# The first layer's expert weights split into float16 halves by four shorter VectorE instructions in place of one

## The diff under test

The high half of w1 and both low halves are each written by four instructions over a quarter of the columns: 512 elements for w1 and 528 for w2. Only the last of the four signals the semaphore. ScalarE's instructions stay as they are.

```diff
+            def pieces(q):
+                n = w_cols[q] // 4
+                return [slice(j * n, (j + 1) * n) for j in range(4)]
+
             def weight_high(i):
                 dve.wait_ge(sm["w_scale"], i + 1)
                 dve.wait_ge(sm["w_sumsq"], 2 * i + 2)
                 place_free(dve, i)
-                v.tensor_scalar(part(i, 0)[:, 0, :], staged(i)[0][:, 0:w_cols[0]], wsc[:, i % 2, 1, 0:1], None,
-                                ALU.mult).then_inc(sm["w_hi0"], 1)
+                for piece in pieces(0):
+                    last = v.tensor_scalar(part(i, 0)[:, 0, piece], staged(i)[0][:, piece], wsc[:, i % 2, 1, 0:1], None, ALU.mult)
+                last.then_inc(sm["w_hi0"], 1)

             def weight_low(i, q):
                 dve.wait_ge(sm[f"w_hi{q}"], i + 1)
-                v.scalar_tensor_tensor(part(i, q)[:, 1, :], staged(i)[q][:, 0:w_cols[q]], wsc[:, i % 2, 1, q:q + 1],
-                                       part(i, q)[:, 0, :], ALU.mult, ALU.subtract).then_inc(sm["w_lo"], 1)
+                for piece in pieces(q):
+                    last = v.scalar_tensor_tensor(part(i, q)[:, 1, piece], staged(i)[q][:, piece], wsc[:, i % 2, 1, q:q + 1],
+                                                  part(i, q)[:, 0, piece], ALU.mult, ALU.subtract)
+                last.then_inc(sm["w_lo"], 1)
```

## What the kernel has to compute

```python
X = np.fft.fft(x, axis=1)              # x: 8 x 3072 x 256
X = np.fft.fft(X, axis=2)
x = X.real.astype(np.float32).reshape(24576, 256)
# then two mixture-of-experts layers: 8 experts, w1: 256 x 1024, w2: 1024 x 256
logits = x @ w_gate                    # second layer: cosine with expert_emb, over tau
expert_idx = np.argmax(logits, axis=1)
gate_w = softmax(logits)[chosen]
for e in range(8):
    mask = expert_idx == e
    out[mask] = gate_w[mask, None] * (np.maximum(x[mask] @ w1[e], 0.0) @ w2[e])
```

## Baseline

| what | value |
|---|---|
| time, median of 3 | 2764.64 us |
| profiled execution | 2761.43 us, span 2759.6 us |
| PE busy | 2579.4 us (93%) |
| DVE busy | 1637.1 us (59%), 5489 instructions |
| ACT busy | 1140.4 us (41%) |
| POOL busy | 751.5 us (27%) |
| last of DVE in the first phase | 387.85 us, for 0.17 us |
| last of POOL in the first phase | 386.47 us, for 2.02 us |
| first load of the first layer | 398.50 us |

### Profiler output for the unedited kernel

The page is one execution under the profiler, slowest core; times in us unless marked ns, Lnnn a source line. Parts: engine busy times, 40 slices in busy tenths (PEclk is TensorE's granted clock), DMA queues, the critical chain, the costliest instruction groups (busy, mean ns, idle before and its releaser), DMA issues. The chain is left out here.

```text
span 2759.6 us, 78967 instructions
## 1 busy us (share of the span) xinstructions
PE 2579.4 (93%) x21956; PEld 2229.1 (81%) x21957; DVE 1637.1 (59%) x5489; ACT 1140.4 (41%) x2732; POOL 751.5 (27%) x715
## 2 busy tenths in 40 slices
PE   7989629999999999999999969999999999999997
PEld 4666418888888888888888859888888888888886
DVE  7888656777777777777778733333333333333332
ACT  1545654545454545454545423333333333333332
POOL 0577752222222222222222201111111111111111
PEclk9999759999999999999999989999999999999999
DMA  6564741222222222222223621111111111111110
GB/s 256 190 243 172 257 149 46 79 76 77 76 77 74 77 73 77 76 77 75 77 74 101 235 78 51 45 50 49 46 48 50 46 49 47 46 47 51 43 48 17
DMA packets 97749, 243.00 MB, mean 88 GB/s; under 512 B 17469, under 2 KB 40009, under 8 KB 90960
## 3 DMA queue, kind: packets, MB, share of 16 engines
q1 hardware_dynamic: 65184, 147.86, 17.3%
q0 software_dynamic: 29040, 75.94, 7.6%
q10 hardware_dynamic: 3392, 17.84, 1.8%
HBM read 144.14 MB, written 101.24 MB: 89 GB/s over the span
## 5 line engine op out<-in xcount | busy, mean ns | idle before, releaser
L1413 PE MATMUL m_y_ps<-wall,m_h 128*128 x9888 | 1133.1, 275 | 13.3 <-ACT m_h L1490 7.8
L1389 PE MATMUL m_h_ps<-m_xT,wall 128*128 128x256 f16 x9888 | 1116.5, 273 | 6.7 <-issue 3.4
L1413 PEld LDWEIGHTS m_y_ps<-wall,m_h 128*128 128x128 f16 x9888 | 960.7, 98 | 149.7 <-issue 20.4
L1389 PEld LDWEIGHTS m_h_ps<-m_xT,wall 128*128 x9888 | 968.7, 98 | 122.3 <-issue 7.9
L1490 ACT ACTIVATE m_h<-m_h_ps 128x512 f16<-128x512 f32 x824 | 486.3, 598 | 877.5 <-PE m_h_ps L1389 875.5
L1616 DVE SCALAR_TENSOR_TENSOR m_h<-m_h_ps,m_h 128x512 f16<-128x512 f32 x824 | 550.4, 688 | 373.3 <-ACT m_h L1490 361.3
L1792 POOL DMA_INDIRECT rows<-m_xout,m_dest x206 | 234.0, 1136 | 856.4 <-DVE m_xout L1700 823.1
L1792 POOL DMA_INDIRECT out<-m_xout,m_dest x206 | 200.4, 973 | 951.5 <-ACT m_xout L1498 918.1
L516 POOL DMA_INDIRECT rows<-rowbuf,dest x192 | 236.5, 1232 | 136.8 <-ACT rowbuf L559 86.8
L1509 ACT ACTIVATE m_sq<-m_y_ps 128x256 f32<-128x256 f32 x206 | 77.2, 380 | 377.3 <-PE m_y_ps L1413 377.3
L1498 ACT ACTIVATE m_xout<-m_y_ps,m_sc 128x256 f32<-128x256 f32 x412 | 172.5, 472 | 102.7 <-DVE m_sc L1652 91.6
(11 more groups left out here) (222 smaller groups left out, 1714.1 us busy)
## 6 DMA issues: line engine op xcount, KB each, us to landing
m_xin<-rows SPq DMA_DIRECT2D x206, 258.0 KB, 2.7
wall<-in_x_fold SPq DMA_DIRECT2D x16, 1536.0 KB, 8.7
m_wf<-in_moe_w SPq DMA_DIRECT2D x32, 512.0 KB, 5.9
w_parts<-m_wparts SPq DMA_DIRECT2D x16, 1024.0 KB, 8.8
wall<-w_parts ACTq DMA_DIRECT2D x16, 1024.0 KB, 4.9
wall<-in_moe_w SPq DMA_DIRECT2D x28, 512.0 KB, 6.6
w2t<-in_w_turned SPq DMA_DIRECT2D x16, 512.0 KB
rows<-zrow SPq DMA_DIRECT2D x14, 258.0 KB, 5.4
```

The lines of the kernel that those rows point to most:

```text
L1389: last = t.matmul(h_ps[:, f // 2, f % 2, :], w[:, wp, c, f * P:(f + 1) * P], xT[:, par, xp, c, :], start=(n == 0), stop=(n == 3 * KC - 1))
L1413: last = t.matmul(y_ps[:, r, 0:cols], h[:, par, hp, f, r * P:(r + 1) * P], w[:, wp, f, 0:cols], start=(n == 0), stop=(n == 3 * FC - 1))
```

## Forecast, written ahead of the run

It took VectorE and GpSimd to run close to the limit in the first 388 us, TensorE to set everything after 400 us. Tail -1.5 us and loop -3 + 1.5 us made about 3 us faster: 2761.6 us, range 2755 to 2768.

## On the chip

Change in run time: -0.43%.

The changed kernel takes 2751.48 us (median of 6 runs, 2748.08 to 2754.13) against 2763.90 us of the kernel before (6 runs, three of them new; 2760.68 to 2764.85): ratio 0.9957, 95% interval 0.9945 to 0.9968.

The account below looks back on a forecast made before the run.

Parts of the forecast that it names:

- Who limits, and what holds GpSimd: First 388 us: VectorE and GpSimd run close to the limit; long VectorE instructions hold GpSimd's scatters until their end.
- VectorE's added cost: Weight halves: 72 more VectorE instructions, 0.34 us per half, 8 us in all, delaying VectorE's last by about 2 us.
- The relief per expert: GpSimd's scatters: about 2.5 per expert, 1 us too long each, lose half or more, 1.3 to 2.5 us per expert.
- The end of the phase: Tail behind the batch loop: relief counts only until VectorE ends last, 1 to 2 us; summed as -1.5 us.
- The loop: Three batches that prepare an expert: 1 us saved each, less what VectorE loses; summed as -3 + 1.5 us.
- The sum: Whole kernel: -1.5 us in the tail, -3 + 1.5 in the loop, about 3 us faster; after 400 us unchanged.
- The range: Kernel time 2755 to 2768 us; chances 0.28 faster by over 0.2%, 0.58 within 0.2%, 0.14 slower by over 0.2%.

## Looking back

### Why the prediction was wrong: right on what holds GpSimd, wrong on what ends the first phase

**The main cause.** A long VectorE instruction keeps GpSimd from finishing the scatter that it is issuing, and GpSimd set the end of the first phase, where its last scatter is followed by a DRAIN of 7.67 us before the first layer may start; by the times of the kernels below it also sets part of the batch loop's pace. With VectorE's instructions kept in number and only their cuts made uneven, so that one long instruction was back in each half, the kernel took 2766.3 us; with even quarters 2754.8 us on the same chip. In the traces of before and after, the 192 scatters fell from 236.5 to 213.3 us, and the first layer's first load moved from 398.50 to 384.37 us; both layers behind it took the same time within about 1 us.

**Who limits, and what holds GpSimd: right.** The prediction read from the scatters' 0.97 us alone and 2 us beside a half, and from their ending 0.84 us behind VectorE's instruction, that GpSimd waits for the end of that instruction. That is what the trace after and the uneven cuts show: beside a first piece of 2024 or 2088 elements a scatter took 2.4 to 2.5 us again, beside quarters 1.0. The Trainium skill, page "SBUF — State Buffer", section "SBUF: two separate sides", says that VectorE and GpSimd share one pair of ports as an exclusive lock that is held for a whole instruction, taken by VectorE in a 2-port mode or, against a GpSimd instruction that reads SBUF, with two SBUF inputs. The trace agrees that a scatter goes on only behind an instruction's end: both the high half (one input, 2048 elements in 1.28 us) and the low halves (two inputs, 2.35 us) held scatters. No run here looked at the ports themselves.

**VectorE's added cost: right in size, half of it in the tail.** Forecast were 0.34 us per half and 8 us in all. Measured: 1.67 against 1.28 us, 2.74 against 2.35, 2.80 against 2.41, so 0.39 us per half, 9.4 us for the 24. Behind the eighth batch it shows as 1.0 us of VectorE's time: from the eighth batch's routing to its last instruction 47.4 us before and 48.4 after, where 2 us were forecast.

**The relief per expert: too small.** Forecast were 1.3 to 2.5 us, from 2.5 scatters per expert, 1 us too long each, that lose half of that or more. Measured: 23.2 / 8 = 2.9 us. In the kernel before, 21 scatters (2.6 per expert) ended 0.84 us behind a half, 1.3 us too long on average against the 0.97 us of an undisturbed one. Beside quarters nearly all of this went, and they took 1.0 to 1.2 us: a boundary came every 0.66 us in the low halves. One scatter, from 355.00 us, took 2.69 us although two pieces ended meanwhile, at 355.48 and 356.15 us, so the next boundary is not always enough; why is not shown. With each half in two pieces, a boundary every 1.24 us, the kernel took 2753.7 us.

**The end of the phase: the step that failed.** The prediction said that in the tail the relief counts only until VectorE ends last, 1 to 2 us, because VectorE's last instruction (388.02 us) and GpSimd's last scatter (388.49 us) lay side by side, and it left out the 10 us that lie behind both, as if they followed on either. They follow on GpSimd alone. In all ten traces the first load starts at the later of two times: 10.0 us behind the end of GpSimd's last scatter, or 1.2 us behind VectorE's last instruction. Before, GpSimd's 10 us ended last: 388.49 + 10.0 = 398.5. After, 371.36 + 10.0 = 381.4 lies ahead of VectorE's 383.16 + 1.2 = 384.4, which is where the load starts. So VectorE had 9.3 us of room (398.5 less 389.2), not half a microsecond, and from the eighth batch's routing to the load the tail fell from 57.9 to 49.6 us: 8.3 us where 1.5 were forecast (the 9.3 us of room less the 1.0 us that VectorE's work grew). Holding the very last scatter back in the changed kernel lengthened this stretch by 7.9 us, to 57.5, and took the kernel to 2763.8 us. Most of the 10 us is one control instruction: in every one of the ten traces GpSimd executes a DRAIN of 7.67 us that starts 1.4 us behind the end of its last scatter, and the load starts 0.95 us behind the DRAIN's end where GpSimd is last. VectorE's takes 0.02 us. DMA moved nothing from about 390 to 398 us in the kernel before. Why GpSimd's DRAIN takes so long, and whether it would be shorter without scatters ahead of it, no run shows.

**The loop: too small.** The prediction's 3 us saved less 1.5 lost was 1.5 us. That GpSimd hardly waits in the loop was read rightly: of the 86.8 us that it waited for ScalarE's rows, 77.3 us lay ahead of its first scatter:

```profile
90.16 1.70 POOL L516 DMA_INDIRECT rows<-rowbuf,dest  x1 [77.26 <-ACT rowbuf L559]
```

Between the second and the eighth batch's routing it was 217.4 us before and 213.1 after, 4.3 us less. With equal instructions and only the loop's cuts made even, the kernel took 2761.6 us in place of 2766.3, and with those behind the loop even already 2754.8 in place of 2760.2. By times, then, the loop's share is about 5 us. The traces show it less well: from uneven to even cuts in the loop this stretch fell by 2.9 us (220.2 to 217.3), while VectorE's waits without shown cause fell by 3.6 us (9.7 to 6.1) as well.

**The sum.** The first load came 14.1 us earlier: 8.3 us in the tail, 4.3 us in the loop, and 1.6 us that were there before the first expert's halves, so not the change's. The layers were 1.6 us longer. Together that is the 12.5 us between the two profiled spans (2759.6 and 2747.1 us).

**The range.** It was built from terms that all leaned on VectorE ending the tail; the rival that the tail is GpSimd's alone, with its whole 10 us, was not priced. A look at what lay between each engine's end and 398.50 us could have raised it: no engine was busy in that gap, and the only long entry of the trace in it is GpSimd's DRAIN.

**What stays open.** With only the experts behind the loop split and the loop's instructions left whole the kernel took 2770.2 us, slower than before by 0.23% (0.13 to 0.32), although its tail had the gain (50.9 us). Its first layer took 16.6 us longer, and in its trace VectorE waited six times in that layer, 34.9 us in all, for nothing that the trace names, against 23.8 us before. With the same number of instructions as the changed kernel, the tail's split gave 2760.2 us and this was gone. The first of these two had 45 VectorE instructions more than the one before; kernels with 24, 27 and 72 more waited there 23.4 to 25.0 us as usual. So the number alone doesn't explain it, and the cause stays open. Nor is it known why VectorE's waits without shown cause in the batch loop came to 2.9 us in the changed kernel and to 9.0 us in another with the same VectorE instructions, which took 2754.8 us where the kernel before took 2761.6. In that one a single scatter beside eight folds in a row, 134.94 us in, took 7.33 us, where four scatters of 1.25 to 1.43 us passed beside the same folds in the changed kernel. The six traces with such a scatter are the six with a VectorE wait of 3.6 us or more near 178 us; why a scatter is at times held past several ends of VectorE's instructions is open.

### What to carry to other kernels

Where GpSimd issues indirect DMAs on the path that sets the time, look at their durations beside VectorE's long instructions. Here two to three times the undisturbed 0.97 us, with an end 0.84 us behind VectorE's, meant that they were held, and cutting VectorE's instructions into pieces of 0.5 to 1.3 us was worth the fixed 0.13 us that each further piece cost. Where a phase ends for all engines together, let GpSimd's last DMA end well ahead of the others; here it takes 8.8 us (10.0 less 1.2). And when two engines seem to end a phase together, look for the delay behind each of them by itself before calling their ends a tie. To test a split, keep the number of instructions and move the cuts.

### What was not expected of the hardware

- GpSimd's DRAIN at the end of the first phase takes 7.67 us in all ten traces, VectorE's 0.02 us. The next phase's first load came 10.0 us after the end of GpSimd's last scatter wherever GpSimd ended it (398.50, 399.51, 399.99, 402.24 and 396.85 us in five kernels), and 1.2 us after VectorE's last instruction wherever that was later.
- A scatter beside instructions of VectorE that follow each other without a pause mostly gets through at the next end (1.43 us beside folds of 0.95 us), but in six of ten traces one was held past seven or more such ends, for 7.1 to 8.0 us.
- VectorE waited for nothing shown, 3.8 to 4.7 us at a time, six times in the first layer of nearly every kernel, and 5.4 to 6.4 us in one with 45 instructions more than before. There the first layer was 16.6 us longer.
- Halves in two pieces were as good for the kernel's time as in four (ratios 0.9959 and 0.9957), though they took only 18.0 of 23.2 us off the scatters: GpSimd's end was no longer what the first load waited for.
